# Fewer filler matmuls in the first tiles, other places for the weight splits, and own buffers for the last slot's h

### Which function is being tuned?

```python
def _attn_ref(q, k, v, i_gate, f_gate, o_gate):          # 4 batches x 8 heads x 768 x 40
...
    for t in range(S):
        kt, vt, qt = (k[:, :, t], v[:, :, t], q[:, :, t])
        m_new = np.maximum(f_gate[:, :, t] + m, i_gate[:, :, t])
        f_stab = np.exp(f_gate[:, :, t] + m - m_new)
        i_stab = np.exp(i_gate[:, :, t] - m_new)
        m = m_new
        C = f_stab[:, :, None, None] * C + i_stab[:, :, None, None] * np.einsum('bhd,bhe->bhde', vt, kt)
        n = f_stab[:, :, None] * n + i_stab[:, :, None] * kt
        h_tilde = np.einsum('bhde,bhe->bhd', C, qt)
        nq = np.einsum('bhd,bhd->bh', n, qt)[:, :, None]
        denom = np.maximum(np.abs(nq), 1.0)
        o = 1.0 / (1.0 + np.exp(-o_gate[:, :, t]))
        y[:, :, t] = o * h_tilde / denom
...
def _moe_ref(x, w_in, w_out):                            # x 3072 x 320, d_ff 2048
    r = np.maximum(x @ w_in, 0.0)
    return (r * r @ w_out).astype(np.float32)
...
def _moe2_ref(x, w_gate, w1, w2):                        # 8 experts of 1024, one for each token
    logits = x @ w_gate
    expert_idx = np.argmax(logits, axis=1)
...
    for e in range(E):
        mask = expert_idx == e
        h = np.maximum(x[mask] @ w1[e], 0.0)
        out[mask] = gate_w[mask, None] * (h @ w2[e])
    return out
```

### What does the change do?

The 27 filler calls of the first three tiles become 16. Weight piece 4 is split in the first tiles, and pieces 5 to 11 in steps 2, 3, 4, 7, 9, 12 and 13 of block 0 (before: pieces 4 to 11 in steps 0, 1, 3, 5, 6, 8, 10 and 12); the scans of the attention tiles stand in steps 1, 6 and 11. The loads on the queue are put in the matching order. GpSimd's search for slots to store skips groups of five. On VectorE the slots whose number is known at run time are nested conditions, not a loop over all. The last slot's h is split into buffers of its own (`last_hi`, `last_lo`, in the place of two raw weight buffers), and its turn stands in the middle of the second product of the slot before it.

```diff
@@ -57,6 +57,7 @@
     EARLY = 4
     SLOTS = EARLY + TILES + E - 1
     FULL = TILES
+    GROUP = 5
     ROW, GATE, TOK = DM + KR + 2, DM + KR, DM + KR + 1
     REGION = T + 2 * P
     AWAY = 1 << 22
@@ -133,6 +134,9 @@
     assert end <= top[0]
     (terms,), end = at(end - 4 * KA * E, ("terms", (P, 2, DM), F32))
     assert end <= top[0]
+
+    (last_hi, last_lo), end = at(raw_at, ("last_hi", (P, NF2, P), F32R), ("last_lo", (P, NF2, P), F32R))
+    assert end <= raw_at + 4 * 2 * PC
 
     acts_at = top[0]
     xT_hi, xT_lo, xT_rest, relu, g, g_hi, g_lo = region(
@@ -290,8 +294,8 @@
         ffn_order = [(0, (j, 0)) for j in range(3)] + [(1, 0), (1, 1)] + [(0, (j, 1)) for j in range(3)]
         ffn_order += [(1, n) for n in range(2, len(cuts(NF)))]
         NFP = len(ffn_order)
-        FIRST_PIECES, FFN_PARTS = 4, 4
-        BLOCK0_AT = (0, 1, 3, 5, 6, 8, 10, 12)
+        FIRST_PIECES, FFN_PARTS = 5, 4
+        BLOCK0_AT = (2, 3, 4, 7, 9, 12, 13)
 
         def ffn_piece(n):
             is_out, of = ffn_order[n]
@@ -419,15 +423,14 @@
             for n in range(2, FIRST_PIECES):
                 load_ffn(n)
             load_tile(0, 3)
-            for n in range(FIRST_PIECES, 2 * FIRST_PIECES):
+            for n in range(FIRST_PIECES, 8):
                 load_ffn(n)
             sp.dma_start(wg[:, 0:2, :], w_gate[0:2 * P, :].rearrange("(j p) e -> p j e", p=P)).then_inc(wg_in, 16)
             sp.dma_start(wg[KR:P, 2, :], w_gate[2 * P:DM, :]).then_inc(wg_in, 16)
             load_tile(0, 4)
-            for n in range(2 * FIRST_PIECES, NFP - 2):
-                load_ffn(n)
+            load_ffn(8)
             load_tile(0, 5)
-            for n in range(NFP - 2, NFP):
+            for n in range(9, NFP):
                 load_ffn(n)
 
 
@@ -655,10 +658,14 @@
                 begin = pool.value_load(begin_i[0:1, bass.ds(e, 1)], min_val=0, max_val=SLOTS)
                 e_end = E - 1 if last_too else e
                 released = pool.value_load(released_i[0:1, bass.ds(e_end, 1)], min_val=1, max_val=SLOTS + 1)
-                for s in range(EARLY, SLOTS):
-                    with pool.If(begin <= s):
-                        with pool.If(released > s + 1):
-                            store_slot(s)
+                for a in range(EARLY, SLOTS, GROUP):
+                    z = min(a + GROUP, SLOTS)
+                    with pool.If(begin < z):
+                        with pool.If(released > a + 1):
+                            for s in range(a, z):
+                                with pool.If(begin <= s):
+                                    with pool.If(released > s + 1):
+                                        store_slot(s)
 
 
 
@@ -769,6 +776,7 @@
                 open_gate(0, 2)
                 split_xhi(0, 1)
                 split_first(3)
+                split_first(4)
                 split_xhi(0, 2)
 
             def half(tiles, m):
@@ -1240,14 +1248,14 @@
                     need(dve, ex_hT, s * 2)
                     dve.tensor_scalar(ex_h[:, n * 512:(n + 1) * 512], bank_h[n][:, :], 0.0, None, ALU.max).then_inc(ex_relu, 1)
 
-            def split_h(s):
+            def split_h(s, to_hi=hT_hi, to_lo=hT_lo):
                 four = NF2 // 2
                 for n, src in enumerate((bank_a, bank_b)):
                     dve.wait_ge(ex_hT, s * 2 + n + 1)
-                    hi = hT_hi[:, n * four:(n + 1) * four, :].rearrange("p c t -> p (c t)")
+                    hi = to_hi[:, n * four:(n + 1) * four, :].rearrange("p c t -> p (c t)")
                     dve.tensor_copy(hi, src[:, :]).then_inc(ex_hhi, 1)
                     dve.wait_ge(ex_hhi, s * 2 + n + 1)
-                    dve.tensor_tensor(hT_lo[:, n * four:(n + 1) * four, :].rearrange("p c t -> p (c t)"), src[:, :],
+                    dve.tensor_tensor(to_lo[:, n * four:(n + 1) * four, :].rearrange("p c t -> p (c t)"), src[:, :],
                                       hi.bitcast(F32), ALU.subtract).then_inc(ex_hsplit, 1)
 
             def scale_y(s):
@@ -1260,12 +1268,11 @@
                 dve.tensor_scalar(y_rows[:, bass.ds(s, 1), :].rearrange("p a n -> p (a n)"), bank_o[0][:, 0:DM],
                                   meta[:, bass.ds(s, 1), 0:1].rearrange("p a n -> p (a n)"), None, ALU.mult).then_inc(slot_scaled, 1)
 
-            def slot(s, first=False, last=False):
+            def slot(s, first=False):
                 relu_h(s)
                 if first:
                     take_turned(2, bank_o)
-                if not last:
-                    split_x(s + 1)
+                split_x(s + 1)
                 if not first:
                     scale_y(s - 1)
                 split_h(s)
@@ -1299,10 +1306,19 @@
             split_h(4)
             with dve.Fori(EARLY + 1, FULL - 1) as s:
                 slot(s)
-            with dve.Fori(FULL - 1, SLOTS - 1) as s:
-                with dve.If(s < last_slot):
+
+            def slots_from(s):
+
+                with dve.If(last_slot > s):
                     slot(s)
-            slot(last_slot, last=True)
+                    if s + 1 < SLOTS - 1:
+                        slots_from(s + 1)
+
+            slots_from(FULL - 1)
+            relu_h(last_slot)
+            dve.wait_ge(lo_split, NFP + (E - 1) * NEP + 2)
+            split_h(last_slot, last_hi, last_lo)
+            scale_y(last_slot - 1)
             scale_y(last_slot)
 
 
@@ -1492,26 +1508,26 @@
             mix(0, 0, 2)
             mix(0, 1, 0)
             pe.wait_ge(gate_act, 5)
+            keep_busy(bank_o[1], 1, HB)
+            mix(0, 1, 2)
             keep_busy(bank_o[1], 2, HB)
-            mix(0, 1, 2)
-            keep_busy(bank_o[1], 6, HB)
             mix(0, 0, 3)
             mix(0, 0, 4)
-            keep_busy(bank_o[1], 4, HB)
+            keep_busy(bank_o[1], 3, HB)
             mix(0, 1, 3)
             mix(0, 0, STEPS)
             mix(0, 1, 4)
             mix(0, 2, 0)
-            keep_busy(bank_o[1], 2, HB)
+            keep_busy(bank_o[1], 1, HB)
             mix(0, 2, 2)
             keep_busy(bank_o[1], 4, HB)
             mix(0, 1, STEPS)
-            keep_busy(bank_o[1], 2, HB)
+            keep_busy(bank_o[1], 1, HB)
             mix(0, 2, 3)
             mix(0, 2, 4)
-            keep_busy(bank_o[1], 4, HB)
+            keep_busy(bank_o[1], 2, HB)
             mix(0, 2, STEPS)
-            keep_busy(bank_o[1], 3, HB)
+            keep_busy(bank_o[1], 2, HB)
             run_blocks(pe, half)
             pe.sem_inc(ex_hready, 2)
             pe.sem_inc(slot_done, 1)
@@ -1556,14 +1572,16 @@
                         ins = pe.transpose(dst[:, c * P:(c + 1) * P], ex_h[:, at_col:at_col + P], ident[:, :])
                     ins.then_inc(ex_hT, 1)
 
-            def ex_second(s, e):
+            def ex_second(s, e, t_hi=hT_hi, t_lo=hT_lo, turn=None):
                 need(pe, slot_scaled, s)
                 pe.wait_ge(lo_split, e * NEP + (NFP + NEP))
                 for c in range(NF2):
                     if c % (NF2 // 2) == 0:
                         pe.wait_ge(ex_hsplit, s * 2 + c // (NF2 // 2) + 1)
+                    if turn is not None and c == NF2 // 2:
+                        ex_transpose_h(turn)
                     hi, lo = 2 * W1C + c * DM, 2 * W1C + W2C + c * DM
-                    for n, (part, col) in enumerate(((hT_hi, hi), (hT_hi, lo), (hT_lo, hi))):
+                    for n, (part, col) in enumerate(((t_hi, hi), (t_hi, lo), (t_lo, hi))):
                         ins = pe.matmul(bank_o[0][:, 0:DM], part[:, c, :], weights(e, col, DM),
                                         start=(c == 0 and n == 0), stop=(c == NF2 - 1 and n == 2))
                 ins.then_inc(slot_done, 1)
@@ -1614,9 +1632,8 @@
                 for par in range(2):
                     with pe.If(last_slot > i * 2 + par):
                         next_slot(i, par)
-            ex_second(last_slot - 1, expert_of(last_slot - 1))
-            ex_transpose_h(last_slot)
-            ex_second(last_slot, expert_of(last_slot))
+            ex_second(last_slot - 1, expert_of(last_slot - 1), turn=last_slot)
+            ex_second(last_slot, expert_of(last_slot), last_hi, last_lo)
 
 
 # ---- launch: one core; inputs and outputs as the reference has them ----
```

### Where does the old version spend its time?

One profiled execution on the slowest core, in us unless ns is written; L12 is line 12 of the kernel. 1 busy time (PEld: TensorE's weight loads), 2 busy tenths in 40 slices (PEclk: granted clock), 3 DMA queues, 4 the chain that ended last, 5 costly groups with the idle time before them and its releaser, 6 DMA issues.

```text
span 814.7 us, 16676 instructions
## 1 busy us (share of the span) xinstructions
PE 778.1 (96%) x5166; PEld 720.1 (88%) x5167; DVE 591.2 (73%) x1364; ACT 253.3 (31%) x520; POOL 429.8 (53%) x588
## 2 busy tenths in 40 slices
PE   8989889999999999999999999998999999999994
PEld 7669889899999999999999999998889998999983
DVE  5856556886887887787788678576976767677672
ACT  3234326235235335235334323454000112021330
POOL 3538766644655655545646544256300355347792
PEclk9999999999999999999999999999999999999999
DMA  9966863333333333233333400545320062516650
GB/s 181 194 136 132 203 143 60 59 60 59 68 57 71 66 63 58 61 59 67 82 59 59 88 1 2 197 116 149 109 67 21 22 216 71 148 36 185 187 149 24
DMA packets 154676, 77.02 MB, mean 95 GB/s; under 512 B 108047, under 2 KB 148495, under 8 KB 154608
## 3 DMA queue, kind: packets, MB, share of 16 engines
q1 hardware_dynamic: 142416, 50.17, 29.9%
q10 hardware_dynamic: 9120, 17.30, 7.5%
q0 software_dynamic: 3072, 8.68, 2.9%
HBM read 64.20 MB, written 13.18 MB: 95 GB/s over the span
## 4 chain that ended last, share of the span: by engine, by line
PE 42%; issue 23%; DVE 18%; POOL 10%; ACT 4%; POOLq 2%; DVEq 0%; ACTq 0%
PE bank_h L1318 11%; PE bank_o L1464 10%; PE bank_b L1376 5%; POOL expert_w L553 5%; DVE terms L958 3%; PE bank_o L1324 3%; PE bank_c L1381 2%; DVE g L890 2%; PE bank_o L1567 2%; PE bank_c L1368 2%; DVE state L1110 2%; DVE decay L1040 1%; POOL g_lo L629 1%; DVE probs L1047 1%; PE bank_h L1542 1%
## 5 line engine op out<-in xcount | busy, mean ns | idle before, releaser
L629 POOL TENSOR_TENSOR g_lo<-g,g_hi 128x128 fp32r<-128x128 f32 x333 | 183.7, 579 | 146.5 <-ACT g_hi L708 146.4
L553 POOL TENSOR_TENSOR expert_w<-raw,expert_w 128x1024 fp32r<-128x1024 f32 (+2 forms) x48 | 105.1, 2214 | 110.9 <-ACT expert_w L679 109.9
L708 ACT CAST g_hi<-g 128x384 fp32r<-128x384 f32 x128 | 66.2, 517 | 251.5 <-DVE g L890 231.3
L1464 PE MATMUL bank_o<-wout_hi,g_hi 128*128 128x320 f32 x384 | 128.8, 335 | 10.9 <-POOL g_lo L629 9.7
L1464 PE MATMUL bank_o<-wout_hi,g_lo 128*128 128x320 f32 x384 | 120.0, 312 | 0.0
L1464 PE MATMUL bank_o<-wout_lo,g_hi 128*128 128x320 f32 x384 | 119.6, 311 | 0.0
L1567 PE MATMUL bank_o<-expert_w,hT_hi 128*128 (+1 forms) x448 | 101.4, 314 | 4.7 <-DVE hT_lo L1250 2.9
L679 ACT CAST expert_w<-raw 128x1024 fp32r<-128x1024 f32 (+2 forms) x48 | 44.1, 980 | 186.3 <-PE bank_h L1546 126.5
L890 DVE TENSOR_TENSOR g<-relu 128x384 f32<-128x384 f32 x128 | 79.0, 618 | 13.4 <-ACT relu L787 10.3
L1464 PEld LDWEIGHTS bank_o<-wout_hi,g_hi 128*128 128x128 f32 x384 | 73.3, 191 | 16.6 <-POOL g_lo L629 12.3
L958 DVE SCALAR_TENSOR_TENSOR terms<-x,gate_cols 128x320 f32<-128x320 f32 x144 | 81.7, 618 | 0.0
(11 more groups left out here) (266 smaller groups left out, 1605.4 us busy)
## 6 DMA issues: line engine op xcount, KB each, us to landing
forget_bc<-forget_rows SPq DMA_DIRECT2D x48, 256.0 KB, 4.5
raw<-in_moe_w_dram ACTq DMA_DIRECT2D x12, 512.0 KB, 3.7
raw<-in_moe_w_dram ACTq DMA_DIRECT2D x12, 480.0 KB, 7.0
ex_x<-regions SPq DMA_DIRECT2D x28, 192.0 KB, 2.3
q_in<-in_q_dram SPq DMA_DIRECT2D x24, 160.0 KB, 3.2
k_in<-in_k_dram SPq DMA_DIRECT2D x24, 160.0 KB, 3.9
v_in<-in_v_dram SPq DMA_DIRECT2D x24, 160.0 KB, 4.3
o_in<-in_o_gate_dram SPq DMA_DIRECT2D x24, 160.0 KB, 4.3
```

What stands on the lines that cost most here:

```text
L553: ins = pool.tensor_tensor(lo[:, here], raw[0:rows, slot, here], hi[0:rows, here].bitcast(F32), ALU.subtract)
L629: ins = pool.tensor_tensor(g_lo[:, r, here], g[:, s, here], g_hi[:, r, here].bitcast(F32), ALU.subtract)
L708: act.copy(g_hi[:, r, :], g[:, s, :]).then_inc(ghi_ready, 1)
L1464: ins = pe.matmul(bank_o[j][:, 0:DM], part[:, r, t], w[:, f, :], start=(f == 0 and n == 0), stop=(f == NF - 1 and n == 2))
```

### How fast was the old version?

| what | value |
|---|---|
| time, median of 3 (lowest, highest) | 818.84 us (817.6, 818.84) |
| profiled execution: time, span | 816.46 us, 814.7 us |
| TensorE matmul busy | 778.1 us (96%) |
| VectorE busy | 591.2 us (73%) |
| GpSimd busy | 429.8 us (53%) |
| ScalarE busy | 253.3 us (31%) |
| mean granted TensorE clock | 0.991 |
| idle time of TensorE before the second product (L1464) that g_lo of GpSimd ended | 9.7 us |

### Faster or slower?

Change in run time: -1.5%.

The kernel with the change takes 805.96 us (median of 4 runs, 805.14 to 806.9) against 818.67 us before: ratio 0.9848, 95% interval 0.9836 to 0.9859, some 12.4 us less (here and below a gain in us is what the recorded ratio takes off the time before; the two medians are 12.7 us apart). The forecast was 806.5 us, between 801 and 814. The sum came out; its terms did not. One measured twice its size, one a third, and one under half, as the traces and the experiments show.

A forecast was written before the change was run, and what follows sets the result against it. The prediction took TensorE to set the time where the change acts. Its terms, about 6.5 (filler) + 4 (splits) + 2.5 (end) = 13 us, less a little for waits that shift, gave 806.5 us, between 801 and 814.

The forecast's parts named there:

- The places of the splits: Block 0: new split places give back 3 to 5 us of TensorE's 9.7 us idle before second products, from g_lo.
- The filler: First three tiles: eleven fewer calls, 9.5 us of TensorE work, start the first feed-forward block 6 to 7 us earlier.
- its strongest way to a slower kernel: First tiles and first block: idle gaps lower the granted clock, matmuls run at half speed, 822 us; slower: 0.05.
- The end: Last slot's h split hidden by new buffers, last expert's split brought forward by GpSimd's shorter search: together 2 to 3 us.

### Why was the prediction right in its sum and wrong in its parts?

**The main cause: the splits ahead of the scans in block 0.** With the new places of the weight splits alone, and all filler and the old end kept, the kernel took 809.89 us against 818.61, ratio 0.9895: 8.6 us (5.7 to 11.5) of the 12.4 us of the whole change. Three splits make most of it, those that stood right ahead of VectorE's scans. The one in step 0 (piece 4) taken out of block 0, with the loads in the matching order, gives 3.5 us (ratio 0.9957); with those of steps 5 and 10 moved one step forward as well the ratio is 0.9905, the same within its interval as with all pieces at their new places.

How such a split costs is read off three engines of the kernel before, around step 5. GpSimd:

```profile
77.82 5.14 POOL L553 TENSOR_TENSOR win_lo<-raw,win_hi 128x256 fp32r<-128x256 f32 x4 [1.44 <-ACT win_hi L679]
82.92 1.28 POOL L629 TENSOR_TENSOR g_lo<-g,g_hi 128x128 fp32r<-128x128 f32 x3
```

ScalarE, which made the high part that this g_lo needs, and VectorE:

```profile
78.19 0.51 ACT L708 CAST g_hi<-g 128x384 fp32r<-128x384 f32 x1 [0.44 <-DVE g L890]
```

```profile
78.07 3.38 DVE L1040 TENSOR_TENSOR_SCAN decay<-forget_bc,ident 128x512 f32<-128x512 f32 x2
```

TensorE, and from the chain of waits nine such matmuls at full clock:

```profile
84.26 0.64 PE L1464 MATMUL bank_o<-wout_hi,g_hi 128*128 128x320 f32 x1 [2.96 <-POOL g_lo L629]
```

```profile
91.17 1.36 PE bank_o L1464 x9
```

GpSimd sat idle 1.44 us until ScalarE, held up by the copies of a new tile, had cast the piece; then the split ran beside the scan and took 5.14 us, while the scan took 3.38 us instead of the 2.34 us that the first tiles show. g_hi was ready at 78.70 us (78.19 + 0.51), but g_lo stood behind the split on GpSimd and began at 82.92 us, 4.2 us late. By estimate 1.44 us of this is the late start and 2.4 us the slower split (5.14 against 2.75 us away from the scans); no run changes one of the two alone. TensorE, whose second product is two steps behind the first, ran dry for 2.96 us, and the nine matmuls behind the gap took 2.77 us where such nine take 1.36: the granted clock from 85 to 90 us was 0.79. With this split one step earlier it took 3.49 us, g_lo followed its g_hi within 0.1 us, and all that TensorE waited for g_lo from 15 to 135 us was 0.7 us.

Instruction by instruction the records read as if the split and the scan took turns: the four subtractions took 0.93, 1.65, 1.63 and 1.04 us, about 0.69 us each in the first tiles, and the two scans 1.76 and 1.69 us, about 1.2 us there. The Trainium skill, in "SBUF — State Buffer", section "Who interferes with whom", states that a VectorE instruction with two SBUF inputs contends with a GpSimd instruction that reads SBUF. By the same section of the Trainium skill the order of issue decides which of the two blocks. The trace agrees: the scan reads two tiles in SBUF, forget_bc and ident, and 5.14 us is near the sum of the two alone, 2.75 + 2.34 us.

**The places of the splits were forecast to give back 3 to 5 us; they gave 8.6.** The mechanism, a split ahead of a g_lo that is due, was right as far as it went, and the term was mis-sized; why two of the splits took over 5 us was not in it. The forecast took 4 us from the 9.7 us of waits, since three splits in neighbouring steps would keep some; the waits fell to 2.5 us, and the slow matmuls behind the longest of them went as well. The forecast had seen one such group (nine matmuls in 2.77 us) and gave it no share of its own.

**The filler was forecast to start block 0 6 to 7 us earlier; this is the step that failed.** Eleven calls are 9.5 us of TensorE, and alone their removal gave 2.1 us by the recorded ratio (0.6 to 3.7); the medians, 815.01 and 818.61 us, are 3.6 us apart. Two things take it back. VectorE gained 2.6 us at tile 0 and lost it at tile 2, whose scan waited 2.49 us for its rows from the DMA and began at 31.30 us, against 31.02 before: the sum had moved tile 2 forward without asking when its data lands. And the granted clock fell behind gaps of TensorE: after 1.41 us of idle time, in which TensorE waited for what VectorE made right behind the late scan, it was 0.55 from 36 to 39 us, and four of the filler calls that were left took 5.33 us, not 3.47. The forecast named this as its strongest way to a slower kernel; it came at a smaller size. In the profiled execution of the whole change the two ate all of it (block 0 starts at 52.23 us, before at 52.20). In one with the filler alone changed the scan waited only 1.11 us, the same four calls ran at full clock, and 3.7 us were left. The ten runs of that kernel spread over 5.6 us, and their granted clock goes with it: 0.984 in the four longest, 0.987 to 0.989 in the others. Why the clock differs from run to run is open.

With those rows loaded first the trace has the scan at 28.58 and block 0 at 49.61 us, so the load does hold the first tiles; but the time, ratio 0.9853 against 0.9848 without that, does not show a gain.

**The end was forecast at 2 to 3 us; it gave 1.1 (0.2 to 2.1; the medians are 1.9 us apart).** The own buffers did hide the split of h, 1.8 us of waiting. But the last two second products share one PSUM bank, and the wait for VectorE to scale the first of them, 1.5 us, had been hidden behind that split and now stands in the open, so the two nearly cancel. The wait for the last expert's weights, which GpSimd's shorter search brings forward, fell from 1.8 to 1.4 us only.

So the total of 805.96 us lies 0.5 us from the forecast because a term 4.6 us too small met two that were 4.4 and 1.4 us too large. That they cancelled is luck.

### What carries over to other kernels?

Judge an engine that feeds TensorE, as GpSimd did here at a busy share of 53%, not by that share but by when the instruction that is due next gets its turn: ask which long instruction stands ahead of it, what that one waits for, and what slows it from another engine. Here the places of a few long instructions were worth 8.6 us and eleven filler calls 2.1. And before a wait that goes is counted as gain, look for the next one that it hides: here a load that landed no earlier, and a PSUM bank shared by two products.

### What did the runs show of the hardware that was not expected?

A split of four subtractions (128x256 each) took 2.75 us away from the scans and 5.14 us beside two of them, and a g_lo of three took 1.28 and 2.83 us; the scans themselves stretched less, from 2.34 to 3.38 us beside the long split and to 2.56 us beside a g_lo.

The same idle time of TensorE, 2.66 us ahead of block 0's first second product, was followed by nine matmuls at full clock in the kernel before (1.58 us in the chain of waits, granted clock 1.00 from 60 to 65 us) and by a granted clock of 0.51 (57 to 60 us) in the kernel with the filler alone changed. In the kernel after, a wait of 1.41 us stood ahead of a granted clock of 0.55 (36 to 39 us). The length of a gap alone did not tell here what the clock does behind it; what else does, the runs do not show.
